# Attention buffers grouped by set, w_v's split begun one head pair earlier, and the last pair's divisions placed in two blocks

**Profile.** How to read it: one execution, slowest core, us unless ns; L and a number is a source line. 1 busy time by engine, 2 the same in 40 slices (tenths; PEclk the granted TensorE clock), 3 DMA queues, 4 the chain that set the end, 5 groups by cost and what they waited for, 6 DMA issues and landing times.

```text
span 719.9 us, 10911 instructions
## 1 busy us (share of the span) xinstructions
PE 687.6 (96%) x3739; PEld 629.2 (87%) x3739; DVE 405.4 (56%) x706; ACT 303.6 (42%) x641; POOL 261.1 (36%) x217
## 2 busy tenths in 40 slices
PE   7799999999999998987999999999999999999998
PEld 6587878778787785787999999998999999999998
DVE  4767798898989799696254553556522131130210
ACT  1366767777768865726152443302121120120210
POOL 6767777777878788350000000139100000000000
PEclk9999999999999999998999999999999999999999
DMA  7011010202020003030000000054000000000000
GB/s 222 1 45 45 23 48 20 67 0 67 0 66 0 22 1 140 26 128 0 1 0 0 0 0 1 11 208 132 1 1 23 22 0 22 22 0 33 11 11 33
DMA packets 23231, 26.16 MB, mean 36 GB/s; under 512 B 13984, under 2 KB 16800, under 8 KB 23200
## 3 DMA queue, kind: packets, MB, share of 16 engines
q1 hardware_dynamic: 23200, 25.76, 11.2%
HBM read 22.61 MB, written 3.15 MB: 36 GB/s over the span
## 4 chain that ended last, share of the span: by engine, by line
PE 78%; DVE 15%; issue 4%; ACT 2%; DMA 1%; POOLq 0%; DVEq 0%; SPq 0%; ACTq 0%
PE ps_s L932 8%; PE ps_s L934 8%; PE ps_v L934 8%; PE ps_s L933 8%; PE ps_v L932 8%; PE ps_v L933 8%; PE ps_v L819 7%; PE ps_x L768 4%; PE ps_s L794 3%; DVE halfmax L1157 3%; PE ps_s L795 3%; DVE sums L1177 2%; PE ps_s L731 2%; PE ps_x L932 2%; PE ps_x L934 2%
## 5 line engine op out<-in xcount | busy, mean ns | idle before, releaser
L1157 DVE TENSOR_REDUCE halfmax<-ps_x 128x1 f32<-128x384 f32 x186 | 99.9, 550 | 27.2 <-PE ps_x L768 26.0
L768 PE MATMUL ps_x<-k,q 128*128 128x384 f32 (+1 forms) x186 | 89.5, 486 | 2.5 <-DVE halfmax L1157 1.4
L464 POOL TENSOR_TENSOR plo<-whole,phi 128x768 fp32r<-128x768 f32 x42 | 79.8, 1900 | 26.4 <-ACT phi L562 22.0
L707 ACT ACTIVATE h2h<-ps_s 128x384 fp32r<-128x384 f32 x48 | 23.6, 492 | 155.3 <-PE ps_s L934 155.3
L819 PE MATMUL ps_v<-probs,vones 128*128 128x384 f32 x216 | 88.2, 498 | 0.6 <-ACT sums L575 0.4
L794 PE MATMUL ps_s<-q,k 128*128 128x384 f32 x192 | 71.7, 374 | 1.6 <-ACT q L551 0.5
L1343 DVE SCALAR_TENSOR_TENSOR h2l<-ps_s,h2h 128x384 fp32r<-128x384 f32 x48 | 26.7, 557 | 74.6 <-ACT h2h L707 74.6
L795 PE MATMUL ps_s<-q,k 98*128 98x384 f32 (+1 forms) x192 | 65.9, 343 | 0.0
L934 PE MATMUL ps_v<-h2h,c2l 128*128 128x384 f32 x192 | 64.1, 334 | 0.0
L932 PE MATMUL ps_s<-uh,c1h 128*128 128x384 f32 x192 | 64.1, 334 | 0.0
L933 PE MATMUL ps_s<-ul,c1h 128*128 128x384 f32 x192 | 64.1, 334 | 0.0
(11 more groups left out here) (175 smaller groups left out, 1781.8 us busy)
## 6 DMA issues: line engine op xcount, KB each, us to landing
stage<-in_w_ch SPq DMA_DIRECT2D x8, 768.0 KB, 4.5
qraw<-in_q_t SPq DMA_DIRECT2D x8, 384.0 KB, 3.3
kraw<-in_k_t SPq DMA_DIRECT2D x8, 384.0 KB, 4.0
vones<-in_v SPq DMA_DIRECT2D x16, 192.0 KB, 2.8
out_t<-result SPq DMA_DIRECT2D x16, 192.0 KB, 1.9
stage<-in_w_k SPq DMA_DIRECT2D x4, 512.0 KB, 3.8
stage<-in_w_v SPq DMA_DIRECT2D x4, 512.0 KB, 3.2
stage<-in_w_tok SPq DMA_DIRECT2D x2, 768.0 KB, 4.5
```

The costliest lines, as they stand in the source:

```text
L464: pool.tensor_tensor(plo[k % 2][:, :], whole[k % 2][:, :], f32(phi[k % 2][:, :]), ALU.subtract).then_inc(plo_done, 1)
L768: pe.matmul(rough_bank(q, n), q1[i][h][r, t * P:(t + 1) * P], k1[i][h][r, half * HALF:(half + 1) * HALF], start=True, stop=True).then_inc( ...
L1157: dve.tensor_reduce(halfmax[:, n // 2, n % 2:n % 2 + 1], rough_bank(q, n), AX.X, ALU.max).then_inc(halfmax_ready, 1)
```

**Timings so far.**

| quantity | value |
|---|---|
| median of 3 runs (lowest to highest) | 723.72 us (722.31 to 723.76) |
| the span of the profiled execution, whose own time is among these three | 719.9 us |
| PE busy over the span | 687.6 us, 96% |
| DVE / ACT / POOL busy | 405.4 / 303.6 / 261.1 us |
| stretch 275 to 300 us (last pair): PE busy, granted clock | 21.13 us, 0.93 |
| stretch 300 to 325 us: PE / DVE / POOL busy, granted clock | 21.01 / 21.84 / 14.80 us, 1.00 |
| stretch 325 to 345 us: PE / DVE / POOL busy, granted clock | 16.59 / 10.95 / 0.00 us, 0.83 |
| stretch 345 to 385 us: PE busy, granted clock | 40.00 us, 1.00 |
| a square (DVE, 128x384) at 321.18 us, POOL idle | 0.55 us |

**Reference program.**

```
# clustered attention, 2 batches x 8 heads, S = 768, D = 64
attn = exp(scores - max); attn = attn / (sum(attn) + 1e-9); out = attn @ v
# channel mixing on x = attention output, [2, 768, 512]
xk = mu_k * x + (1 - mu_k) * x_prev;  xr = mu_r * x + (1 - mu_r) * x_prev
k = relu(xk @ w_k);  v = (k * k) @ w_v;  r = sigmoid(xr @ w_r);  x = r * v
# token mixing and a second channel mixing
u = x + (relu(x.T @ w_tok1) @ w_tok2).T
y = u + relu(u @ w_ch1) @ w_ch2
```

**Patch.** The attention buffers are allocated set by set, so that w_v's tiles lie where the first set is. POOL's wait before w_v's pieces goes from the end of pair 7 to the end of pair 6. The six divisions of the last pair stand after squares 2, 4 and 6 of block 0 and of block 1, and block 1 is taken out of DVE's loop.

```diff
-    qraw = [sb(attn, f"qraw{i}", [P, S]) for i in range(2)]
-    kraw = [sb(attn, f"kraw{i}", [P, S]) for i in range(2)]
-    q1, q2, k1, k2 = ([[sb(attn, f"{n}_{i}{h}", [P, S], F32R) for h in range(2)] for i in range(2)]
-                      for n in ("q1", "q2", "k1", "k2"))
-    vones = [[sb(attn, f"vones{i}{h}", [P, KC, P]) for h in range(2)] for i in range(2)]
+    qraw, kraw, vones = [], [], []
+    q1, q2, k1, k2 = [], [], [], []
+    for i in range(2):
+        qraw.append(sb(attn, f"qraw{i}", [P, S]))
+        kraw.append(sb(attn, f"kraw{i}", [P, S]))
+        for n, tiles in (("q1", q1), ("q2", q2), ("k1", k1), ("k2", k2)):
+            tiles.append([sb(attn, f"{n}_{i}{h}", [P, S], F32R) for h in range(2)])
+        vones.append([sb(attn, f"vones{i}{h}", [P, KC, P]) for h in range(2)])
...
-        pool.wait_ge(head_ready, 2 * PAIRS)
+        pool.wait_ge(head_ready, 2 * (PAIRS - 1))
         for n in range(N_W1, N_WV):
             cut(n)
...
-                if isinstance(j, int) and j == 0 and f < KC:
-                    divide(PAIRS - 1, 1, f)
+                if isinstance(j, int) and j < 2 and f in LAST_DIVIDES_AT:
+                    divide(PAIRS - 1, 1, KC // 2 * j + LAST_DIVIDES_AT.index(f))
...
+        LAST_DIVIDES_AT = (2, 4, 6)
         squares(0)
         block_end(0)
-        with dve.Fori(1, NBLK - 1) as j:
+        squares(1)
+        block_end(1)
+        with dve.Fori(2, NBLK - 1) as j:
             squares(j)
             block_end(j)
```

**Outcome.** The kernel needs nearly the same time, 0.3% less.

The changed kernel takes 720.92 us (median of 20 runs, 718.17 to 723.00) against 723.52 us before (median of 20 runs, 720.97 to 726.21). The ratio is 0.997, with a 95% interval of 0.9957 to 0.9982: the medians are 2.6 us apart, and the interval allows a gain of 1.3 to 3.1 us. The spans of the two profiles, 719.9 us before and 720.0 us after, hide this gain, because the same code ahead of the change took different times in them. The TensorE (PE) matmul that turns the last pair's maxima began at 281.82 us before and at 284.19 us after. So the traces are compared from that matmul on. The second is block 0: it ends where the last gate product of block 0 starts on VectorE (DVE).

What follows compares the result with a forecast made beforehand. PE was taken to set the time nearly everywhere, standing still in block 0. Gaining 9.5 us there less 3.3 us given back in the last pair made 6.2 us gained, 717.5 us, with a range of 714 to 721 us.

Steps and rivals of the forecast that it cites:

- 9.5 us won in block 0: Block 0 of the first channel mixing: 10.3 us are lost, 0.8 us of the gate wait stays, 9.5 us gained.
- GpSimd's split of w_v is what disturbed block 0: Block 0: squares wait out GpSimd's w_v instructions on DVE, 2.77 us instead of 0.55, making the gate late by 7.40 us.
- GpSimd starts on w_v as soon as w_k's and w_r's parts are made: Last pair: GpSimd's four w_v pieces, about 15 us, start at 285.5 us and end near 301.
- the last pair gives back 3.3 us: Last pair: DVE's mixing ends 4 to 5 us later, the last exponentials and PE's start of block 0 about 3.3 us later.
- The mixing was to end 4 to 5 us later: Last pair: eight subtractions and three divisions meet GpSimd, each GpSimd instruction letting about one through; mixing ends 4 to 5 us later.
- the way to the other side: Last pair: stalls come one after another, 8 us and more, the clock falls, kernel takes 726 us; chance of slower 0.05.
- the divisions in block 1 cost nothing: Block 1: the divisions moved there cost nothing, DVE being idle for half of it.

**Why the prediction was right on block 0 and wrong on the last pair.**

The forecast was 717.5 us, a gain of 6.2 us as the difference of 9.5 us won in block 0 (the first block of the channel mixing behind attention) and 3.3 us lost in the last pair of heads. Measured were 720.92 us, a gain of 2.6 us. The pair's end is counted here from the matmul that turns the pair's maxima. The main cause of so small a gain: GpSimd's split of w_v, moved into the last pair, made VectorE's (DVE's) two-input instructions there wait, ScalarE (ACT), in program order, held the exponentials for TensorE (PE) back behind DVE's late mixing, and the pair's end took 24.65 us in place of 17.91; with the split cut down to 8 columns it took 18.02 us again, and the kernel 712.36 us (6.6 of the 8.6 us between that kernel and the changed one lie in the pair's end and block 0, the rest in code ahead of both that is the same).

- **That GpSimd's split of w_v is what disturbed block 0** was right. With the split gone from it the wait for the gate went from 7.40 us to about 0.4, the granted clock of the block from 0.93 to 1.00, and the block from 51.90 to 42.89 us: 9.0 us won, where 9.5 were forecast. The earlier split does that alone: with all six divisions back in block 0 the block took 42.87 us.
- **That GpSimd starts on w_v as soon as w_k's and w_r's parts are made** was right: 3.7 us after the matmul that turns the last maxima in the forecast (285.5 less 281.82), and in the trace (287.86 less 284.19). It ended 18.8 us after that matmul; the forecast had it at 301 us, 19.2 us after.
- **That the last pair gives back 3.3 us** is the term that failed. It measured 6.74 us. By the two stretches the gain is 2.27 us in place of 6.2, and 3.4 us of that miss are here, 0.5 in block 0. The direction and the carrier were right: DVE's mixing late, ACT in program order, exponentials late. Two sizes were not. The mixing was to end 4 to 5 us later and ended 6.74 later; and of that delay only 3.3 us were to reach the exponentials, where all of it did, the last ones beginning 6.77 us later. With ACT's share of the mixing put behind the pair, PE passed the pair in 18.13 us with GpSimd nearly as busy in it (17.02 us against 18.50).
- **Which instructions wait** is the likely reason why that term was too small. The forecast let about one DVE instruction through for each of GpSimd's eight, but it counted only subtractions and divisions as instructions that wait. The trace after shows eight for eight with the three multiply-and-adds of `mixed` among them, which took 1.39, 2.44 and 1.38 us in place of 0.62. That is 3.35 us more. DVE's busy time in the pair grew by 9.68 us (13.95 to 23.63), and its idle time there shrank by 2.94 us (3.96 to 1.02); the difference is the 6.74 us. Less the 3.35 us it would be 3.4, about what was forecast. That is an estimate from these rows: no run kept `mixed` alone from waiting. The reading error was to know two-input DVE operations as the ones that wait and not to apply that to `mixed`, which reads `xt` and `shifted`. The Trainium skill, SBUF — State Buffer, section "SBUF: two separate sides", says that a DVE operation with two SBUF inputs and a GpSimd operation that reads SBUF exclude each other for a whole instruction, the one that starts first going ahead. The trace agrees: `mixed` took 2.44 us beside a GpSimd subtraction of 2.42 us, and 0.62 us once GpSimd was done.
- **That the clock could fall in the last pair** stood in the forecast only as the way to the other side. It fell in part. The stretch's granted clock was 0.86 (before: 0.91), and of the 6.74 us PE's busy time has 2.47 us (17.41 to 19.88) and its idle time 4.27 us (0.50 to 4.77). After PE's pauses some matmuls went at 0.52 us in place of 0.34.
- **That the divisions in block 1 cost nothing** was right, but they win nothing either once the split is gone from block 0: with all six back in block 0 the pair's end and block 0 stayed within 0.02 us each, 67.51 us in all against 67.54. With the split left in block 0, the spread divisions cut its gate wait from 7.40 to 5.07 us, and with them alone the kernel took 721.35 us. The two parts of the change work on the same wait and do not add up: from that matmul to the end of the kernel the spread divisions alone win 1.85 us, the earlier split alone 2.12, both together 2.27.

What stays open: the code ahead of the last pair, the same in all six kernels but for where the buffers lie, ended between 281.34 and 284.19 us in the six profiles. Most of that lies between the first and the second matmul group that turns maxima in attention, which are 18.13 us apart in the fastest and 22.32 us in the slowest. The granted clock of that stretch was 1.00 in the three fastest, where it took 18.1 to 18.3 us, and 0.65, 0.67 and 0.72 in the others, where it took 22.3, 21.6 and 20.0 us. Why the clock differed there was not found, and it does not explain the whole times: of the changed kernel's twenty runs the eleven with the lower mean clock (0.969 to 0.974) have a median of 720.27 us, the nine others (0.992 to 0.995) one of 721.09. It is why stretches and not spans are compared here. It also means that medians over four to ten runs (719.52 us with the divisions put back, over four) order these kernels less surely than the stretches do.

**What to carry to other kernels.**

Moving GpSimd work from one stage to another moves with it the waits that it causes on DVE. Before moving it, count in the new stage every DVE instruction with two inputs in SBUF, the fused multiply-and-add included, let one of them wait for each GpSimd instruction (eight for eight here), take off only the time in which DVE would have stood idle, and follow who waits for the rest. Where an engine that works in program order has the wait ahead of work for the bottleneck (here the mixing ahead of the exponentials), take the delay to reach the bottleneck in full: 6.74 us of late mixing were 6.74 us of PE here. When two parts of a change shorten the same wait, measure each alone: here either one brought most of it, 1.85 and 2.12 us of 2.27.

**What the runs showed of the hardware that was not expected.**

A GpSimd copy of one input also holds DVE up, not only its subtractions: `mixed` took 1.39 us beside the copy of 1.10 us at 287.86 us. The length of the DVE instruction hardly matters either. In the run with the mixing behind the pair a 128x128 multiplication, 0.29 us alone, began at 282.23 us and took 2.77 us, beside a GpSimd subtraction of 3.44 us that had begun at 281.40 us. So a short instruction that begins after GpSimd's costs about what is left of GpSimd's, and splitting DVE's work into small pieces there would probably make it worse (an inference from these rows, not run). One that begins first does not pay: the multiplication at 292.88 us in the changed kernel, 0.10 us ahead of GpSimd's subtraction, kept its 0.29 us. Dense transfers did not matter to the pair: with GpSimd's split cut down to 8 columns its end took 18.02 us at a DMA share of 0.60, against 17.91 us at 0.14 in the kernel before.
